# Attention: a head weighed in two bursts of three key tiles in place of three bursts of two

### What does this kernel compute?

```python
# q, k, v: (2, 8, 768, 64) float32; proj: (64, 6)
q_bucket = sum(((q @ proj) > 0) * 2 ** arange(6))      # k_bucket in the same way
mask = q_bucket[:, :, :, None] == k_bucket[:, :, None, :]
scores = where(mask, scale * q @ k.T, -1e9)
attn = exp(scores - max(scores, -1))
x = (attn / (sum(attn, -1) + 1e-9)) @ v
x = heads_side_by_side(x)                               # (1536, 512)
x = soft_moe(x, phi, w1, w2)                            # 8 experts of 4 slots
out = (h * tanh(softplus(h))) @ w_out                   # h = x @ w_in
```

### What was edited?

In heads 1 to 15 the weighing of the head before follows slots 2 and 5, three key tiles each time, where it followed slots 1, 3 and 5 with two. The matmuls and their order among themselves stay.

```diff
                 if i + LEAD < T * G:
                     scores(i + LEAD)
-                if h >= 1 and s % 2 == 1:
-                    weigh(h - 1, s - 1)
-                    weigh(h - 1, s)
+                if h >= 1 and s % 3 == 2:
+                    for k in range(s - 2, s + 1):
+                        weigh(h - 1, k)
             for k in range(T):
                 weigh(G - 1, k)
```

### Where does the old version spend its time?

How to read it: one execution, slowest core, us unless ns; L and a number is a source line. 1 busy time by engine, 2 the same in 40 slices (tenths; PEclk the granted TensorE clock), 3 DMA queues, 4 the chain that set the end, 5 groups by cost and what they waited for, 6 DMA issues and landing times.

```text
span 467.0 us, 7328 instructions
## 1 busy us (share of the span) xinstructions
PE 439.9 (94%) x2631; PEld 300.1 (64%) x2631; DVE 286.4 (61%) x515; ACT 312.1 (67%) x471; POOL 119.0 (25%) x91
## 2 busy tenths in 40 slices
PE   5579999999999999999999889986999899999997
PEld 3457666666667666666666332235888788878885
DVE  6564755646656556555663451149999877777761
ACT  5678688787887877878783210067887777777761
POOL 2050404013040040400000000012444555545552
PEclk9999999999999999999999899998999999999999
DMA  6796967688676895868628589994000200010002
GB/s 151 165 216 136 190 140 148 127 319 216 138 168 141 309 252 123 265 138 274 233 82 333 208 306 396 386 387 148 0 0 1 90 2 0 0 57 33 0 1 90
DMA packets 50675, 74.38 MB, mean 159 GB/s; under 512 B 24798, under 2 KB 27718, under 8 KB 50590
## 3 DMA queue, kind: packets, MB, share of 16 engines
q1 hardware_dynamic: 50354, 73.57, 54.4%
q10 hardware_dynamic: 288, 0.39, 0.2%
HBM read 51.45 MB, written 3.15 MB: 117 GB/s over the span
## 4 chain that ended last, share of the span: by engine, by line
PE 75%; DVE 13%; ACT 6%; issue 4%; SPq 1%; DMA 1%; DVEq 0%; ACTq 0%
PE unit L352 31%; PE o_acc L352 24%; PE unit L1126 13%; DVE fu L993 3%; DVE fe L985 2%; DVE nmax L834 2%; PE o_acc L1086 2%; ACT fr L746 2%; ACT fr L748 1%; DVE g L1004 1%; PE unit L1198 1%; DVE wo_lo L972 1%; PE o_acc L1154 1%; SPq L384 1%; DMA op<-cuts 1%
## 5 line engine op out<-in xcount | busy, mean ns | idle before, releaser
L834 DVE TENSOR_REDUCE nmax<-unit 128x1 f32<-128x768 f32 x96 | 91.7, 956 | 81.4 <-PE unit L352 80.5
L644 ACT ACTIVATE probs<-unit,shift,keep 128x768 f32<-128x768 f32 x96 | 95.5, 994 | 50.0 <-DVE shift L837 49.9
L352 PE MATMUL unit<-op 128*128 128x512 f32 (+1 forms) x384 | 91.5, 360 | 2.1 <-DMA op<-cuts 2.1
L1126 PEld LDWEIGHTS unit<-ident,probs 128*128 128x128 f32 x576 | 62.6, 140 | 39.7 <-ACT probs L644 24.6
L1126 PE MATMUL unit<-ident,probs 128*128 128x128 f32 x576 | 81.7, 278 | 6.2 <-ACT probs L644 5.9
L653 ACT COPY turned<-unit 128x768 f32<-128x768 f32 x96 | 76.5, 797 | 0.3 <-PE unit L1126 0.3
L352 PE MATMUL o_acc<-turned,vn 128*64 128x384 f32 x384 | 71.9, 498 | 0.0
L609 POOL TENSOR_TENSOR g_lo<-g,g_hi 128x1024 fp32r<-128x1024 f32 x18 | 55.8, 3098 | 48.5 <-ACT g_hi L739 48.5
L352 PEld LDWEIGHTS unit<-op 128*128 128x128 f32 x384 | 58.2, 189 | 11.5 <-issue 6.7
L544 POOL TENSOR_SCALAR cuts<-qk_t 128x768 fp32r<-128x768 f32 x14 | 11.6, 834 | 133.3 <-ACT qk_t L636 104.7
L746 ACT ACTIVATE fr<-fu,two 128x1024 f32<-128x1024 f32 x24 | 27.7, 1153 | 22.5 <-DVE fu L993 22.3
(11 more groups left out here) (149 smaller groups left out, 561.4 us busy)
## 6 DMA issues: line engine op xcount, KB each, us to landing
w<-in_moe_w SPq DMA_DIRECT2D x16, 2048.0 KB, 11.3
op<-cuts SPq DMA_DIRECT2D x30, 384.0 KB
op<-cuts SPq DMA_DIRECT2D x32, 192.0 KB
w_in_sb<-in_moe_w_in SPq DMA_DIRECT2D x4, 1024.0 KB, 14.2
wo_raw<-in_moe_w_out SPq DMA_DIRECT2D x4, 1024.0 KB, 14.7
vn<-in_v SPq DMA_DIRECT2D x8, 384.0 KB, 3.2
out_x<-stage SPq DMA_DIRECT2D x12, 256.0 KB, 2.2
qn<-in_q SPq DMA_DIRECT2D x14, 192.0 KB, 4.2
```

Source lines behind the costliest of these rows:

```text
L352: return nc.tensor.matmul(out_, lhsT, rhs, start=start, stop=stop, skip_group_check=True)
L644: sc.activation(probs[i % 3][:, :], unit("S", i)[:, 0:S], ACT.Exp, bias=shift[:, g % 4, t:t + 1], scale=keep[:, g % 4, t:t + 1], accum_out ...
L834: ve.tensor_reduce(nm, unit("S", i)[:, 0:S], AX.X, ALU.max, negate=True).then_inc(max_done, 1)
L1126: ins = nc.tensor.transpose(u[:, f], probs[i % 3][:, f], ident[:, :])
```

### What were the times without the change?

| What | Value |
|---|---|
| median of 3 runs | 469.53 us (468.77 to 469.94) |
| the profiled execution, its own time | 468.95 us |
| its span in the profile | 467.0 us |
| TensorE matmul, busy share of the span | 94% |
| ScalarE, VectorE, busy share of the span | 67%, 61% |
| TensorE busy between 108 and 132 us (in attention) | 23.95 us of 24.00 |
| ScalarE, VectorE busy in the same stretch | 18.13 us, 13.74 us |
| granted TensorE clock in that stretch | 1.00 |

### What was predicted before the run?

TensorE was taken to set the pace in attention. Thirty triples' stalls of 1.14 us make 34 us, less 7 us for side pieces, about 27 us more: 496.5 us, range 486 to 503 us.

### Did it help?

Change in run time: +6.1%.

| | before | with two bursts of three |
|---|---|---|
| median | 469.15 us (467.33 to 469.94, 4 runs) | 497.36 us (495.58 to 500.51, 4 runs) |
| ratio, 95% interval | | 1.0614 (1.0573 to 1.0654) |
| profiled execution: own time, span | 468.95 us, 467.0 us | 500.51 us, 497.5 us |
| turn of the output after the last weighing begins at | 251.06 us | 281.24 us |
| TensorE matmul busy, whole span | 439.9 us (94%) | 441.0 us (89%) |

The kernel is 28.2 us slower by the medians. The last row but one places the loss: in the profiled executions 30.2 us of the 30.5 us between the spans are there when attention ends. TensorE is busy for nearly the same time (441.0 against 439.9 us); its gaps grew.

The account below looks back on a forecast made before the run.

Parts of the forecast that it names:

- The need of 3.53 us: Attention: the shortest way from a tile's scores through maximum and exponentials to its turn, read where nothing is weighed, takes 3.53 us.
- The 0.3 us to spare: Kernel before, bursts of two: scores to turn takes 3.83 us, so the 3.53 us are hidden with only 0.3 us left.
- The stall of 1.14 us in a plain triple: Third tile of three slots, no burst before its turn: TensorE has 2.39 us of work where 3.53 are needed, stalling 1.14 us.
- The side pieces: In about 20 triples a turn of the output or a half turn fills some 0.35 us, taking 7 us off.
- Late half turns: Attention: half turns that wait for ScalarE's late copies may give one or two us back.
- The fewer bursts: Heads 1 to 15: one burst less per head saves 0.1 us of switching, fifteen times.
- The way to the other side: Attention: exponentials come early enough after all and one burst less per head saves 0.1 us fifteen times, ending at 468 us.
- The sum: Whole kernel: 34 us of stalls less 7 us, about 27 us more, giving 496.5 us.
- The rival, burst length: Attention: a long burst starves VectorE and ScalarE, or each burst has its own price (0.1 us tried); no chance given.

### Why was the prediction right?

**The main cause.** The time went up by 28.2 us, to 497.36 us, because every third tile lost the weighing that used to hide its way through VectorE and ScalarE. From the start of a tile's scores to the start of its turn, row maximum and exponentials need 3.52 us. With bursts of two, one burst fell into every such interval; with bursts of three, one interval in three has none, and TensorE idles. Its waits for exponentials went from 1.4 to 31.0 us. Two runs show that this is the cause, and that neither VectorE's load nor TensorE's own work sets the time: with the row maximum of the changed kernel taken over half of the keys, 0.40 us shorter, the waits fell by 0.40 us each and the kernel by 11.9 us, to 485.45 us; and with 20 us of superfluous scores put into the gaps, the changed kernel took 498.52 us (495.44 to 499.64), within the spread of its runs without them (495.58 to 500.51).

**The need of 3.53 us.** The prediction took the time that a tile needs from its scores to its turn from the first head, where nothing is weighed. It measured 3.52 us in the changed kernel, in triples with and without a side piece between scores and turn. Reading a latency off a place where nothing hides it held.

**The 0.3 us to spare.** The prediction took the 3.83 us of such an interval in the kernel before, less the 3.53, as slack. These rows of the kernel before, ScalarE's and TensorE's weight load (PEld), show none:

```profile
113.91 0.79 ACT L653 COPY turned<-unit 128x768 f32<-128x768 f32 x1
...
114.59 1.00 ACT L644 ACTIVATE probs<-unit,shift,keep 128x768 f32<-128x768 f32 x1
...
115.47 0.21 ACT L644 ACTIVATION_READ_ACCUMULATOR probs<-unit,shift,keep 128x1 f32 x1
...
115.80 0.64 PEld L1126 LDWEIGHTS unit<-ident,probs 128*128 128x128 f32 x6 [0.22 <-ACT probs L644]
```

The exponentials followed ScalarE's copy of the tile before without a pause and were done at 115.68 (115.47 and 0.21 us); the weight load of the turn waited for them, and the turn began 0.15 us after them, at 115.83. In the changed kernel the turn at 127.00, with its visible wait, also began 0.15 us after its exponentials (126.66 for 0.19). So in this interval the kernel before was already released by the exponentials: its scores held TensorE for 0.89 us (115.83 less 114.94) where 0.79 do before a turn that does not wait. This does not touch the forecast, which used the 3.53 us, but the margin was nothing rather than 0.3 us.

**The stall of 1.14 us in a plain triple.** This is the wait forecast where no side piece lies between a tile's scores and its turn. It measured 1.20 us. The difference is that scores followed by a turn hold TensorE for 0.79 us (124.27 less 123.48), where the prediction used the 0.87 us of scores followed by a burst.

**The side pieces.** They were said to take some 0.35 us off in about 20 triples; the waits of that kind are 0.88 us, 0.32 us less than the plain ones, and there are 20 of them in the trace.

**Late half turns.** That half turns wait for ScalarE's copies and give "one or two" us back was argued, not priced. In the changed kernel the half turn of slot 5 starts at 110.90, just after ScalarE's copy of the piece before (110.34 for 0.50 us), 0.99 us after its slot's turn at 109.91; in the kernel before such a half turn followed its turn by 0.65 us (131.06 less 130.41). But there the half turn of slot 3 was late in its place, 0.86 us after its turn (126.04 less 125.18). The half turns lie in six heads; over all of them their weight loads wait for these copies by

```profile
PEld o_acc L1086 <- ACT qk_t L636: 1.5, 6, 0.3
```

in the kernel before and

```profile
PEld o_acc L1086 <- ACT qk_t L636: 2.3, 6, 0.4
```

in the changed one. So about 0.8 us came back, an estimate from these two rows.

**The fewer bursts.** The way to the other side had two parts: exponentials that come early enough after all, which the 29.6 us of new waits refute, and 0.1 us gained for each burst saved. The sign of the second was right and the size too small: with one key tile after each slot, 45 bursts more than the kernel before, the time was 476.49 us, 7.0 us more, which is 0.156 us for each, net. At that price the 15 bursts that the change saves are worth 2.3 us, an estimate, and they were left out of the sum.

**The sum.** The prediction had 34 less 7, about 27 us, and 496.5 us. The runs have 29.6 us of new waits and 0.8 us of late half turns, less 2.3 us of bursts, about 28 us, beside a measured 28.2 us; the terms come from single profiled executions, so agreement to the tenth proves nothing. The mechanism was right; that the forecast came within 1 us is partly luck, as the stalls came out 2 to 3 us too small in it and the price of bursts was left out, and the two nearly cancel.

**The rival, burst length.** It is not what costs. With none, one and two key tiles after the three slots no burst is longer than before, and the kernel still took 478.08 us, with waits of 0.40 us where one tile and no side piece lies in the interval; with three in a row the same interval, holding no tile, waits for 1.20 us.

### What carries over to other kernels?

In a loop that issues work a fixed number of slots ahead, count the filler between the issue and the use of each item, not the average over the loop: here the mean filler stayed the same, and one interval in three fell short by 0.9 to 1.2 us. Grouping filler into longer runs saves a little at each start (0.16 us here) and is worth it only so far as every interval keeps enough. An interval that looks 0.3 us longer than it need be may have no slack at all: look at what released its last step, as here the exponentials did already in the kernel before. A stretch where nothing hides the latency, such as the first pass of a pipeline, is the place to read what an interval needs.

### What had not been expected of the hardware

A burst of one key tile held TensorE for 0.79 us, of two for 1.44 and of three for 2.08 us (122.85 less 120.77): 0.64 to 0.65 us for each further tile, and about 0.15 us once for each burst. The neighbours change too: a turn held TensorE for 0.63 us behind a burst (123.48 less 122.85) and for 0.57 us behind scores (124.84 less 124.27), and scores for 0.90 us ahead of a burst (128.50 less 127.60) and for 0.79 us ahead of a turn.

In the profiled execution of the changed kernel TensorE's granted clock fell at the end of attention. Its windows (columns: stretch, its length, then busy us with records of TensorE's matmuls, its weight loads, VectorE, ScalarE and GpSimd, the granted clock, the DMA share, GB/s):

```profile
252.00:270.00 18.00, 15.91 (x106) 10.84 (x103) 8.65 (x24) 12.95 (x23) 0.00 (x0) 1.00 0.34 117
270.00:277.00 7.00, 5.09 (x26) 2.91 (x26) 2.68 (x11) 3.01 (x5) 0.00 (x0) 0.76 0.23 63
273.00:274.00 1.00, 1.00 (x6) 0.87 (x5) 0.23 (x2) 0.42 (x1) 0.00 (x0) 0.50 0.00 0
277.00:281.00 4.00, 4.00 (x28) 1.63 (x24) 0.00 (x0) 0.48 (x1) 0.00 (x0) 1.00 1.02 415
```

The mean of 0.76 says that part of these 7 us ran at 1.2 GHz and part at 2.4 GHz; each microsecond from 273 to 276 has 0.50. TensorE had been idle for 1.91 us just before, in the last wait of the last head, and the turn that follows took 1.40 us where the turns in the timelines above took 0.82 to 0.88. The kernel with superfluous scores has the same idle time of 1.91 us in its last wait, and again a granted clock of 0.76 between 270 and 277 us. With the row maximum over half of the keys that wait was 1.51 us, the granted clock stayed at 1.00, and the 36 records of weighing behind it took 6.03 us in place of 7.10. The waits of 0.9 and 1.2 us elsewhere in attention left the granted clock at 1.00. So the loss is 1 to 2 us, an estimate from the turn and the weighing, in two profiled executions, and no part of the main cause; that the idle time is what lowered the clock is not shown.
